# Inverse transform: another order of VectorE's steps, and TensorE's rows products ahead of the inverse ones

## What was changed

TensorE's and ScalarE's loops take `rows` of the unit after next, and the copies after it, before the inverse products instead of after them. VectorE's `spectrum` is split in two (the waits go to its first half), and the odd fold moves from behind it to between unfolding and signs, the real part to between signs and the sum of halves.

```diff
 pe:
             if g < NG:
                 cols(g)
+            if g + 2 < NG:
+                rows(g + 2)
             if 0 <= t - 2 < NT:
                 irows(t - 2)
             if 0 <= t - 1 < NT:
                 icols(t - 1)
-            if g + 2 < NG:
-                rows(g + 2)
 act:
             if g < NU:
                 keep_spectrum(g)
+            if g + 2 < NG:
+                after_rows(g + 2)
             if 0 <= t - 2 < NT:
                 after_irows(t - 2)
             if 0 <= t - 1 < NT:
                 after_icols(t - 1)
-            if g + 2 < NG:
-                after_rows(g + 2)
 dve:
         def spectrum(t):
 
+            y = Y[t % 2].rearrange("p a c r f -> p (a c) r f")
+            p = PR.rearrange("p h x (s f) -> p h x s f", f=H1)
+            return y, p
+
+        def real_part(t):
+
             dve.wait_ge(prod_done, 2 * t + 2)
             if t >= 2:
                 dve.wait_ge(icols_mm, t - 1)
-            y = Y[t % 2].rearrange("p a c r f -> p (a c) r f")
-            p = PR.rearrange("p h x (s f) -> p h x s f", f=H1)
+            y, p = spectrum(t)
             nc.vector.tensor_tensor(out=y[:, :, 0, :], in0=p[:, 0, 0], in1=p[:, 1, 1], op=ALU.subtract
                                     ).then_inc(yr_done, 1)
+
+        def imaginary_part(t):
+
+            y, p = spectrum(t)
             nc.vector.tensor_tensor(out=y[:, :, 1, :], in0=p[:, 0, 1], in1=p[:, 1, 0], op=ALU.add
                                     ).then_inc(y_ready, 1)
...
             if t >= 2:
                 unfold(t - 2)
+            if t + AHEAD < NT:
+                fold_odd(t + AHEAD)
+            if t >= 2:
                 turn_sign(t - 2)
+            if t < NT:
+                real_part(t)
+            if t >= 2:
                 add_halves(t - 2)
             if t < NT:
-                spectrum(t)
-            if t + AHEAD < NT:
-                fold_odd(t + AHEAD)
+                imaginary_part(t)
             if t >= 2:
                 finish(t - 2)
```

## What the kernel has to compute

```python
def _attn_ref(x, v, pos_emb, w1, w2):
    h_filt = (np.maximum(pos_emb @ w1, 0.0) @ w2) * np.exp(-0.01 * pos)[:, None]
    u = x * v                                   # (2, 11456, 128)
    Uf = np.fft.rfft(u, n=2 * S, axis=1)
    Hf = np.fft.rfft(h_filt, n=2 * S, axis=0)
    y = np.fft.irfft(Uf * Hf[None], n=2 * S, axis=1)[:, :S, :]
    return x * y

def reference(...):
    x = attn_ref(...).reshape(22912, 128)
    x = moe(x)          # 8 experts, top 1, hidden 1024
    return moe2(x)      # 8 experts, top 1, hidden 1024, cosine gate
```

## Where the time went without the edit

| What | Value |
| --- | --- |
| device time, median of 3 | 1885.7 us |
| span of the profiled execution | 1986.1 us (its own device time was not recorded) |
| inverse units 64, start of one to start of the next (L594 at 403.40 and 409.78 us) | 6.38 us |
| VectorE busy, 300 to 400 us | 98.97 of 100 us |
| TensorE busy, 300 to 400 us | 99.42 of 100 us |
| ScalarE busy, GpSimd busy, 300 to 400 us | 50.47, 51.88 us |
| ScalarE's copies after one `rows` product (L483, L485) | 0.88 + 0.94 us |
| granted TensorE clock, 200 to 500 us | 1.00 |
| VectorE's L618 in the unit of the rows below | starts 407.16, ends 407.78 us |

### Its profile

How to read it: one execution, slowest core, us unless ns; L and a number is a source line. 1 busy time by engine, 2 the same in 40 slices (tenths; PEclk the granted TensorE clock), 3 DMA queues, 4 the chain that set the end, 5 groups by cost and what they waited for, 6 DMA issues and landing times.

```text
span 1986.1 us, 36335 instructions
## 1 busy us (share of the span) xinstructions
PE 1878.3 (95%) x9936; PEld 1438.8 (72%) x9936; DVE 1458.4 (73%) x3289; ACT 1161.3 (58%) x2461; POOL 919.0 (46%) x889
## 2 busy tenths in 40 slices
PE   9999999999988599999999999999799999999998
PEld 6776776677668477676676666667688888888886
DVE  4658999999976766655655665666577777777776
ACT  1885555555434266656556656657466666666665
POOL 1445555555522156665665665667333333333333
PEclk9999999999989799999999999999899999999999
DMA  2003555556848211111111111122611121121221
GB/s 88 1 9 97 110 126 122 124 126 150 190 74 176 58 50 37 44 40 36 42 42 36 41 41 39 42 41 54 129 45 43 47 63 44 45 84 43 80 68 59
DMA packets 233466, 138.24 MB, mean 70 GB/s; under 512 B 142184, under 2 KB 221170, under 8 KB 233250
## 3 DMA queue, kind: packets, MB, share of 16 engines
q1 hardware_dynamic: 211490, 97.46, 21.4%
q0 software_dynamic: 21888, 39.70, 7.3%
HBM read 96.13 MB, written 43.09 MB: 70 GB/s over the span
## 4 chain that ended last, share of the span: by engine, by line
PE 46%; DVE 23%; issue 16%; POOL 9%; ACT 3%; another core or an unknown queue 1%; DMA 1%; SPq 1%; ACTq 1%; DVEq 0%; POOLq 0%
PE ps L1582 12%; PE ps L1578 11%; PE ps L1579 10%; DVE POOLED L594 6%; POOL moe_x L2074 4%; POOL rows L2067 4%; DVE ps L603 3%; PE ps L411 3%; PE ps L424 3%; DVE POOLED L639 2%; DVE POOLED L610 2%; DVE POOLED L629 2%; DVE POOLED L627 2%; POOL moe_norm L2088 1%; PE ps L1204 1%
## 5 line engine op out<-in xcount | busy, mean ns | idle before, releaser
L2500 POOL DMA_INDIRECT out<-moe_o,moe_idx x192 | 187.4, 976 | 383.2 <-DVE moe_o L2425 331.3
L1956 DVE SCALAR_TENSOR_TENSOR moe_h_lo<-ps,moe_h_hi 128x512 fp32r<-128x512 f32 x376 | 257.8, 689 | 138.3 <-issue 68.5
L2415 DVE SCALAR_TENSOR_TENSOR moe_h_lo<-ps,moe_h_hi 128x512 fp32r<-128x512 f32 x384 | 260.1, 689 | 119.9 <-ACT moe_h_hi L2349 94.6
L1582 PE MATMUL ps<-moe_h_lo,moe_w_hi 128*128 128x512 f32 x760 | 311.5, 410 | 17.1 <-issue 7.6
L1578 PE MATMUL ps<-moe_x_hi,moe_w_hi 128*128 128x512 f32 x760 | 312.0, 410 | 14.7 <-DVE moe_w_lo L1927 5.1
L1578 PE MATMUL ps<-moe_h_hi,moe_w_hi 128*128 128x512 f32 x760 | 308.3, 406 | 2.4 <-ACT moe_h_hi L1840 1.3
L1840 ACT ACTIVATE moe_h_hi<-ps 128x512 fp32r<-128x512 f32 x376 | 216.4, 618 | 148.2 <-PE ps L1582 89.2
L1582 PE MATMUL ps<-moe_x_lo,moe_w_hi 128*128 128x512 f32 x760 | 299.2, 394 | 0.0
L1579 PE MATMUL ps<-moe_x_hi,moe_w_lo 128*128 128x512 f32 x760 | 298.0, 392 | 0.0
L1579 PE MATMUL ps<-moe_h_hi,moe_w_lo 128*128 128x512 f32 x760 | 296.9, 391 | 0.0
L2349 ACT ACTIVATE moe_h_hi<-ps 128x512 fp32r<-128x512 f32 x384 | 230.0, 599 | 108.8 <-PE ps L1582 85.6
(11 more groups left out here) (257 smaller groups left out, 3219.7 us busy)
## 6 DMA issues: line engine op xcount, KB each, us to landing
moe_x<-rows SPq DMA_DIRECT2D x49, 260.0 KB
X<-in_x SPq DMA_DIRECT2D x64, 192.5 KB, 5.4
V<-in_v SPq DMA_DIRECT2D x64, 192.5 KB, 4.4
XF<-in_xf SPq DMA_DIRECT2D x64, 192.5 KB, 2.6
moe_w_raw<-in_moe_w SPq DMA_DIRECT2D x24, 512.0 KB
SPEC<-attention SPq DMA_DIRECT2D x23, 512.0 KB, 7.7
attention<-POOLED SPq DMA_DIRECT2D x48, 220.0 KB
rows<-moe_out,moe_r_idx POOLq DMA_INDIRECT x196
```

Source lines behind the costliest of these rows:

```text
L1582: return nc.tensor.matmul(o, hi, m_lo, start=False, stop=stop)
L1956: nc.vector.scalar_tensor_tensor(out=h_lo[c][:], in0=ph[c % 4][:], scalar=0.0, in1=h_hi[c][:].bitcast(F32), op0=ALU.max, op1=ALU.subtract) ...
L2415: nc.vector.scalar_tensor_tensor(out=h_lo[c][:], in0=ph[c % 4][:], scalar=0.0, in1=h_hi[c][:].bitcast(F32), op0=ALU.max, op1=ALU.subtract) ...
L2500: pool.indirect_dma_start(dst, bass.IndirectOffsetOnAxis(ap=idx[:, a:a + 1].bitcast(U32), axis=0), o[:, a, :], None, bounds_check=last_row ...
```

## Forecast, written ahead of the run

VectorE was taken to bound the transform's 6.38 us unit; 0.23 us off gives 6.15, but TensorE and ScalarE's copies keep it at 6.2 to 6.25. So 0.15 us on about 60 units, 9 us less: 1876.7 us, range 1870 to 1886.

## Measured

Change in run time: +0.57%.

The changed kernel took 1897.5 us (median of 4 runs, 1892.39 to 1898.45), the kernel before 1886.1 us on the same chip: ratio 1.0057, 95% interval 1.0044 to 1.007. It is slower by about 11 us, where 9 us less had been forecast.

The account below looks back on a forecast made before the run.

Parts of the forecast that it names:

- What bounds the stage: Inverse transform, 200 to 500 us: VectorE, busy 99% of each 6.38 us unit, alone is held by its chain of waits.
- the two dependent gaps: VectorE's L610 and L618 each read the result just ahead; filling both gaps takes 0.11 + 0.12 = 0.23 us off a unit.
- The change puts an independent operation into each gap: On VectorE, odd fold goes ahead of L610 and real part ahead of L618, bringing a unit down to 6.15 us.
- TensorE's floor: TensorE's products are the next limit: without a wait of some 0.2 us they need about 6.17 us a unit.
- The rival: Longer ring over rows product and ScalarE's copies holds unfolding 0.4 us late: 6.6 us a unit, about 1899 us; slower 0.12.
- the ring: Waits from fold to fold over the rows product, ScalarE's copies and VectorE's unfolding: forecast about 6.2 us, rival 6.6 us.
- the 6.2 of the forecast: Time from fold to fold with ScalarE's needed copy behind 1.82 us of rows copies; 6.2 to 6.25 us a unit expected.

## Afterwards

### Why the prediction was wrong

The forecast was 9 us less (1876.7 us); the changed kernel took 11 us more (1897.5).

**What bounds the stage: right.** VectorE was said to set the pace of the transform's units. It was busy 99% of each 6.38 us unit before and 100% of 6.60 after, though the 100% holds 0.48 us in which it was held.

**What the two dependent gaps cost: right.** Two operations of VectorE read what the one just ahead of them wrote. The forecast took 0.23 us off a unit for putting an independent operation behind the unfolding and another behind the signs. With GpSimd's even fold cut short, the new order takes 6.12 us a unit instead of 6.38, so the gaps are worth 0.26. With the real part alone moved (one gap filled, all else as before), a unit takes 6.25 us and the kernel 1877.6 us instead of 1884.2.

**The step that failed: "The change puts an independent operation into each gap".** The operation put into the first gap was VectorE's odd fold, and it was priced at 0.53 us wherever it stands. It is independent of its neighbours on VectorE, but not of GpSimd. It reads two inputs from SBUF, and its new place, 3.0 us into the unit, lies under GpSimd's even fold, which reads SBUF until 3.6 us. There it ends only 0.47 us after the even fold: it takes 1.08 us instead of 0.61, and the next operation of VectorE starts 0.48 us later. This is the main cause of the outcome: 6.12 + 0.48 = 6.60 us a unit, 0.22 more than before, 13.1 us over the 57 units of the steady stretch. GpSimd's work on a unit is started by VectorE's output multiply at the end of a unit, so the two keep step and collide in every unit: 3.53 us from the end of that multiply to the end of the even fold, 0.39 to the operation behind the odd fold, and 2.68 from there to the end of the next multiply, 6.60 together. With TensorE's and ScalarE's old order and the odd fold in its new place, the kernel took 1896.0 us, the same loss; with GpSimd's even fold shortened from 1.12 to 0.26 us in the changed kernel, the odd fold took 0.61 us, and a unit 6.12.

The Trainium skill, page "SBUF — State Buffer", section "Who interferes with whom", says that a VectorE instruction with two SBUF inputs contends with a GpSimd instruction that reads SBUF, and not with one that only writes it. The same page, section "Summary: rules for kernel authors", adds that the one issued second is blocked until the first has finished. The traces here agree where VectorE comes second: the odd fold ends 0.47 us after the even fold, and VectorE's operations keep their 0.60 us under GpSimd's memset.

Both the place of the even fold and the hold could be read in the profile before. GpSimd's even fold ran from 2.48 to 3.6 us of the unit, and at the end of the stage the output multiply took 3.70 us instead of 0.61 and ended 0.46 us after a GpSimd operation of 3.55 us.

**TensorE's floor: nearly right.** The forecast was that TensorE's products alone need about 6.17 us a unit; with the even fold cut short a unit took 6.12, with TensorE busy without a break.

**The rival: its number was met, its mechanism was not.** The forecast's way to a loss was the ring from the odd fold over the rows product and ScalarE's copies to the unfolding and back, 6.6 us a unit and 1899 us. The time fits, but with that order taken out the loss stayed (1896.0 us). The ring itself is real: with TensorE's and ScalarE's new order alone, over VectorE's old one, units took 8.47 us at full clock and most of them 9.75 at a lower one, and the kernel 2064.3 us. In the changed kernel the ring is just as long as a unit: 2.14 us from the unfolding's start to the end of the odd fold and 4.46 from there to the next unfolding, 6.60. But the collision is in it. With the odd fold at 0.61 us it is 6.12, and not the 6.2 of the forecast or the 6.6 of the rival.

**The end of the stage gave a little back.** Before, three VectorE operations stood under GpSimd's long routing operations (3.13, 3.14 and 3.70 us); after, two did (2.60 and 3.14), as the third long operation of GpSimd fell on VectorE operations that read PSUM. With the rest of the tail that is 2.6 of the 13.1 us.

Not tried: the full new order with the odd fold kept clear of GpSimd's reads, with all of the work done.

### What to carry to other kernels

Before an operation of VectorE is moved, look at what GpSimd does at the new place: in this kernel an operation with both inputs in SBUF, put under a GpSimd operation that reads SBUF, took 1.08 us instead of 0.61, and the profile calls that busy. Fill the gaps under GpSimd's work with operations that read one input from PSUM (they kept their 0.62 us there), and put those with two SBUF inputs where GpSimd waits. A loss that matches a rival's number is no proof of the rival; taking out one half of the change told the two apart.

### What was not expected of the hardware

- An operation of VectorE held by GpSimd ended 0.46 to 0.48 us after GpSimd's end, whether the latter had run 1.12 or 3.55 us. That is most of its own 0.61 us, as if nearly the whole operation ran after it.
- With TensorE's new order alone, TensorE paused 1.6 to 2.1 us in each unit, and the mean granted clock was 0.85: 1.00 (full speed) in a unit of 8.47 us, 0.82 to 0.83 in those of 9.75, where part of the products ran at half speed. So most units lost another 1.3 us. With gaps of 0.3 us a unit, as after the change, the clock stayed at 1.00.
